# One-hots of 16 columns per VectorE instruction, rows for the second experts stored as two f16 halves, and another place for the first row list

### What does this kernel compute?

```python
x = attention(q, k, v, tau)          # over channels, C = 256; 2 x 5056 = 10112 rows
# first mixture: expert = argmax over 8 gates
x[mask] = gate_w * eom * (relu(x[mask] @ w1[e]) @ w2[e])
# second mixture: every expert takes exactly cap = N // 8 = 1264 rows
logits = x @ w_gate
order = np.argsort(-logits.flatten())
for idx in order:                    # best pairs first
    tok, e = idx // E, idx % E
    if assigned[tok] >= 0 or counts[e] >= cap:
        continue
    assigned[tok] = e; counts[e] += 1
out[mask] = relu(x[mask] @ w1[e]) @ w2[e]     # D = 256, F = 1024
```

### What does the change do?

The slot one-hots of 16 row columns are made by one tensor_tensor instruction (six for each list) in place of 86 tensor_scalar instructions; for that the constants are f16 and replicated, and the one-hots lie with the column index innermost, so that inverse() reads its operands with strides. The first experts' output rows are written to HBM as an f16 high and an f16 low half in the same 256 words: the high half by ScalarE as before, the low half by a new VectorE instruction for each tile in rows_mixed(). SyncE issues their stores in place of ScalarE. After the gather TensorE transposes the halves as f16 (twice as many transposes, into one bank), and one ScalarE instruction copies both; rows3_low() and its VectorE instruction are gone, and marked() moves to ScalarE. The first row list is made before the second phase begins, not during its first three digits. Some memsets move from the start of the routing into the first experts' loop, and items of one tile alternate between two banks for their output. The scheduler's estimates are changed too.

```diff
-HOT = 6
+HOT = 16
 HOTS = -(-NTS // HOT)
-LISTED = [(0, 5), (5, 10), (10, HOTS)]
-LIST_AT = {ph: (0, 1, 2) if ph == 1 else (1, 3, 5) for ph in range(1, PHASES)}
+LISTED = [(0, 2), (2, 4), (4, HOTS)]
+LIST_AT = {ph: (0, 0, 0) if ph == 1 else (1, 3, 5) for ph in range(1, PHASES)}
...
+        early = ph and LIST_AT[ph][-1] == 0
         if ph:
             routing.append(("off", "PE", 0.2, (ph - 1,)))
+        if early:
+            routing.append(("slots", "DVE", 1.3, (ph - 1,)))
+            for b in range(len(LISTED)):
+                inverse(ph - 1, b)
         routing.append(("best", "DVE", 4.6, (ph,)))
-        if ph:
+        if early:
+            routing.append(("rows", "DVE", 0.4, (ph - 1,)))
...
+    to_slot = [r.take(P * n, F16).rearrange("p (s j) -> p s j", j=n)
+               for n in (min(HOT, NTS - b * HOT) for b in range(HOTS))]
+    to_tile = r.take(NTS * TE, F16).rearrange("p (t i) -> p t i", t=TE)
+    valued = r.take(NTS * 2 * TE, F16).rearrange("p (v t i) -> p v t i", v=2, t=TE)
...
+    iota_s = attn[:, 0:P * HOT // 2].bitcast(F16).rearrange("p (s j) -> p s j", j=HOT)
+    iota_t = Room(arena, AWORDS - TW - NTS * TE // 2, AWORDS - TW).take(NTS * TE, F16).rearrange("p (t i) -> p t i", t=TE)
+    ident_h = sb("ident_h", [P, P], F16)
...
+        def x2_store(o):
+            v, nt = ITEMS[o]
+            e.wait_ge(s_x2, o + 1)
+            e.wait_ge(s_row2, o + 1)
+            e.dma_start(x2_dram.rearrange("(p i) w -> p i w", p=P)[:, v:v + nt, :],
+                        x2[o % 3][:, 0:nt, :]).then_inc(t_x2[o % 3], 16)
+        for i in range(NI + 4):
+            if i < NI:
+                xs_load(i)
+            if i >= 4:
+                x2_store(i - 4)
...
-            if i:
-                e.wait_ge(s_x2, i)
-                e.wait_ge(s_L, i)
+            free = i - 1 if i and ITEMS[i - 1][1] == 1 else i
+            if free:
+                e.wait_ge(s_x2, free)
...
-            for t, rows in tiles_of(g):
-                m = e.transpose(bank[6][:, t * P:t * P + rows], x3[g % 3][0:rows, t, h * P:(h + 1) * P],
-                                ident[0:rows, 0:rows])
+                e.wait_ge(s_x3split, KC * g + h)
+            for low in range(2):
+                for t, rows in tiles_of(g):
+                    m = e.transpose(turn_bank[:, low, t * P:t * P + rows],
+                                    row_half(x3[g % 3][0:rows, t], low)[:, h * P:(h + 1) * P], ident_h[0:rows, 0:rows])
             m.then_inc(s_x3T, 1)
...
-                m = e.matmul(rb[:, B_LIST + b * 2 * TE:B_LIST + (b + 1) * 2 * TE], to_slot[:, i, :],
-                             valued[:, i, :, :].rearrange("p v t -> p (v t)"), start=(i == lo), stop=(i == hi - 1))
+                m = e.matmul(rb[:, B_LIST + b * 2 * TE:B_LIST + (b + 1) * 2 * TE], to_slot[i // HOT][:, :, i % HOT],
+                             valued[:, :, :, i].rearrange("p v t -> p (v t)"), start=(i == lo), stop=(i == hi - 1))
...
-                    m = e.activation(x[:, t, 0:C], bank[4 + t][:, 0:C], ACT.Copy, scale=yc[:, 2, t:t + 1])
-                m.then_inc(s_x2, 1)
-                e.wait_ge(s_x2, o + 1)
-                e.wait_ge(s_row2, o + 1)
-                e.dma_start(x2_dram.rearrange("(p i) w -> p i w", p=P)[:, v:v + nt, :],
-                            x[:, 0:nt, :]).then_inc(t_x2[o % 3], 16)
+                    m = e.activation(row_half(x[:, t], 0), y_bank(o, t)[:, 0:C], ACT.Copy, scale=yc[:, 2, t:t + 1])
+                m.then_inc(s_y2high, 1)
...
-                e.activation(x3_16[g % 2][:, a:a + n], bank[6][:, 0:n], ACT.Copy).then_inc(s_x3high, 1)
+                e.activation(x3_16[g % 2].rearrange("p (l h n) -> p l h n", l=2, h=KC)[:, :, h, 0:n],
+                             turn_bank[:, :, 0:n], ACT.Copy).then_inc(s_x3split, 1)
...
+            e.wait_ge(s_y2high, o + 1)
+            for t in range(nt):
+                m = e.scalar_tensor_tensor(out=row_half(x[:, t], 1), in0=y_bank(o, t)[:, 0:C], scalar=yc[:, 2, t:t + 1],
+                                           in1=row_half(x[:, t], 0), op0=ALU.mult, op1=ALU.subtract)
+            m.then_inc(s_x2, 1)
...
-            for i in range(b * HOT, min((b + 1) * HOT, NTS)):
-                m = e.tensor_scalar(to_slot[:, i, :], iota_p, part_f[:, i:i + 1], None, ALU.is_equal)
-            m.then_inc(s_hots, 1)
+            n = min(HOT, NTS - b * HOT)
+            e.tensor_tensor(out=to_slot[b], in0=iota_s[:, :, 0:n],
+                            in1=part_f[:, b * HOT:b * HOT + n].unsqueeze(1).to_broadcast([P, P, n]),
+                            op=ALU.is_equal).then_inc(s_hots, 1)
...
-            e.wait_ge(s_x3high, KC * g + h + 1)
-            e.tensor_tensor(out=x16[:, (KC + h) * S:(KC + h) * S + n], in0=bank[6][:, 0:n], in1=x16[:, h * S:h * S + n],
-                            op=ALU.subtract).then_inc(s_x3low, 1)
```

More of the change, by code:

```diff
@@ L211, in second_stage @@
     clock, end = {"PE": 0.0, "DVE": 0.0, "ACT": 0.0, "POOL": 0.0}, {}
-    hop = 0.15
+    hop = 0.06
     def inverse(k, b):
-        routing.append(("inv", "PE", 1.9, (k, b)))
+        routing.append(("inv", "PE", 0.8, (k, b)))
     for ph in range(PHASES):
+        early = ph and LIST_AT[ph][-1] == 0
         if ph:
             routing.append(("off", "PE", 0.2, (ph - 1,)))
+        if early:
+            routing.append(("slots", "DVE", 1.3, (ph - 1,)))
+            for b in range(len(LISTED)):
+                inverse(ph - 1, b)
         routing.append(("best", "DVE", 4.6, (ph,)))
-        if ph:
+        if early:
+            routing.append(("rows", "DVE", 0.4, (ph - 1,)))
+        elif ph:
             routing.append(("slots", "DVE", 1.3, (ph - 1,)))
         for d_ in range(DIGITS):
[L224 to L227, removed]
+            for b in range(len(LISTED)) if ph and not early else ():
+                if LIST_AT[ph][b] == d_:
+                    inverse(ph - 1, b)
+            routing += [("above", "DVE", 1.75, (ph, d_)), ("count", "PE", 0.4, (ph, d_))]
+            if ph and not early and d_ == LIST_AT[ph][-1]:
                 routing.append(("rows", "DVE", 0.4, (ph - 1,)))
-            routing += [("cnt8", "DVE", 0.5, (ph, d_)), ("same", "PE", 0.2, (ph, d_)), ("full", "DVE", 0.2, (ph, d_)),
-                        ("one", "PE", 0.2, (ph, d_)), ("dig", "DVE", 0.5, (ph, d_))]
-        routing += [("sel", "DVE", 2.0, (ph,)), ("gts", "PE", 0.3, (ph,)), ("take", "DVE", 3.6, (ph,))]
+            routing += [("cnt8", "DVE", 0.45, (ph, d_)), ("same", "PE", 0.12, (ph, d_)), ("full", "DVE", 0.17, (ph, d_)),
+                        ("one", "PE", 0.12, (ph, d_)), ("dig", "DVE", 0.35, (ph, d_))]
+        routing += [("sel", "DVE", 2.6, (ph,)), ("gts", "PE", 0.3, (ph,)), ("take", "DVE", 3.6, (ph,))]
     for k in (PHASES - 1, PHASES):
@@ L261, in mlp_at @@
         if name == "turn":
-            need = [("gather", g)] + ([("xlow", g, 0)] if key[1] else [("xlow", g - 1, 1)] if g else [])
+            need = [("gather", g)] + ([("split", g, 0)] if key[1] else [("split", g - 1, 1)] if g else [])
         elif name == "hid":
             u = g * FC + key[1] - 4
-            need = [("xlow", g, 1)] + ([("low", u // FC, u % FC)] if u >= 0 else [])
+            need = [("split", g, 1)] + ([("low", u // FC, u % FC)] if u >= 0 else [])
         else:
@@ L277, in place_mlp @@
         if name == "turn":
-            emit("xhigh", "ACT", 0.6, key, done)
-            lows.append(("xlow", 0.6, key, clock["ACT"] + hop))
             if key[1] == 0:
-                lows.append(("mark", 0.2, (g,), 0.0))
+                emit("mark", "ACT", 0.2, (g,), end["gather", g])
+            emit("split", "ACT", 0.95, key, done)
         elif name == "hid" and key[2]:
@@ L324, in second_stage @@
             if name == "slots":
-                fill += [("tens", 0.9, (key[0], b), clock["R"]) for b in range(3)]
-                fill += [("hots", 0.6, (key[0], b), clock["R"]) for b in range(HOTS)]
+                fill += [("tens", 0.6, (key[0], b), clock["R"]) for b in range(3)]
+                fill += [("hots", 1.4, (key[0], b), clock["R"]) for b in range(HOTS)]
             gathers()
@@ L468, in program @@
     same_m, one_set, one_all = r.take(P, F16), r.take(P, BF16), r.take(P, BF16)
-    dc_i, dc_p, iota_p = r.take(P), r.take(P), r.take(P, F16)
+    dc_i, dc_p = r.take(P), r.take(P)
     offs = r.take(7 * 16).bitcast(I32)
@@ L482, in program @@
     key, open_i, pbest, owner, gt, taken = (r.take(NTS) for _ in range(6))
-    tie, rank, mine, place, idle = (r.take(NTS) for _ in range(5))
+    tie, rank, mine, place, idle, index_f = (r.take(NTS) for _ in range(6))
     slot_i, slot_t, slot_p = (r.take(NTS).bitcast(I32) for _ in range(3))
-    tile_f, part_f, index_i = r.take(NTS), r.take(NTS), r.take(NTS)
+    tile_f, part_f, index_i = r.take(NTS, F16), r.take(NTS, F16), r.take(NTS, F16)
     pref_b = r.take(EX, BF16)
@@ L494, in program @@
     r = Room(arena, 6144, AWORDS - TW)
-    to_slot = r.take(NTS * P, F16).rearrange("p (i s) -> p i s", i=NTS)
```

(110 more changed lines are left out.)

5 lines of the change are left out of this document (removed).

### What does the profiler show before the change?

The page is one execution under the profiler, slowest core; times in us unless marked ns, Lnnn a source line. Parts: engine busy times, 40 slices in busy tenths (PEclk is TensorE's granted clock), DMA queues, the critical chain, the costliest instruction groups (busy, mean ns, idle before and its releaser), DMA issues.

```text
span 1516.4 us, 29503 instructions
## 1 busy us (share of the span) xinstructions
PE 1246.4 (82%) x10115; PEld 989.6 (65%) x10115; DVE 1065.5 (70%) x3390; ACT 500.1 (33%) x1114; POOL 312.9 (21%) x324
## 2 busy tenths in 40 slices
PE   7795897459999999999998217857979797988997
PEld 6683895348888888887887114544747474756676
DVE  5699437857667777676544797979897989895332
ACT  4445214313444444445433002212222222322332
POOL 5415324620000000000000003131324132413331
PEclk9896658769999999999999557979999999989999
DMA  8694726233545555455110011212121112231110
GB/s 294 213 385 168 294 108 238 90 105 126 189 154 186 184 189 186 164 192 185 47 40 27 4 56 39 77 36 80 49 78 53 74 49 78 61 122 46 42 49 24
DMA packets 59707, 181.19 MB, mean 119 GB/s; under 512 B 8656, under 2 KB 22864, under 8 KB 56496
## 3 DMA queue, kind: packets, MB, share of 16 engines
q1 hardware_dynamic: 41328, 136.72, 26.0%
q0 software_dynamic: 11472, 31.24, 6.3%
q10 hardware_dynamic: 6768, 11.36, 2.0%
HBM read 128.38 MB, written 50.91 MB: 118 GB/s over the span
## 4 chain that ended last, share of the span: by engine, by line
PE 38%; DVE 31%; issue 5%; ACT 3%; DMA 1%; POOL 1%; ACTq 0%; POOLq 0%; DVEq 0%; SPq 0%
PE bank L837 10%; PE bank L857 10%; PE bank L917 9%; DVE arena L1688 8%; PE bank L899 6%; DVE arena L1511 3%; DVE W L1734 3%; DVE arena L1197 3%; DVE arena L1461 2%; PE bank L884 1%; PE bank L941 1%; ACT arena L1102 1%; DVE W L1727 1%; PE bank L824 1%; DVE arena L1427 1%
## 5 line engine op out<-in xcount | busy, mean ns | idle before, releaser
L837 PE MATMUL bank<-arena,W 128*128 128x256 f16 (+1 forms) x2256 | 241.7, 266 | 20.9 <-DVE arena L1427 20.9
L857 PE MATMUL bank<-W,arena 128*128 x2064 | 239.9, 276 | 1.9 <-ACT arena L1089 1.9
L837 PEld LDWEIGHTS bank<-arena,W 128*128 x2256 | 207.1, 98 | 52.3 <-issue 26.2
L917 PE MATMUL bank<-W 128*128 128x256 f16 (+1 forms) x1920 | 237.6, 283 | 0.0
L899 PE MATMUL bank<-W 128*128 128x512 f16 (+1 forms) x1152 | 222.9, 346 | 9.5 <-DVE W L1734 8.5
L857 PEld LDWEIGHTS bank<-W,arena 128*128 128x128 f16 x2064 | 200.9, 98 | 32.3 <-issue 2.1
L917 PEld LDWEIGHTS bank<-W 128*128 128x128 f16 (+1 forms) x1920 | 191.1, 104 | 24.9 <-DVE W L1734 0.6
L1461 DVE SCALAR_TENSOR_TENSOR arena<-bank,arena 128x512 f16<-128x512 f32 (+1 forms) x188 | 115.2, 640 | 122.1 <-ACT arena L1071 122.0
L899 PEld LDWEIGHTS bank<-W 128*128 128x128 f16 x1152 | 108.2, 98 | 91.7 <-DVE W L1734 12.0
L1734 DVE SCALAR_TENSOR_TENSOR W<-bank,W 128x512 f16<-128x512 f32 (+1 forms) x192 | 109.3, 591 | 73.7 <-ACT W L1120 73.0
L1925 POOL DMA_INDIRECT W<-rows_mixed,row_of x80 | 86.6, 1082 | 355.5 <-DVE row_of L1705 272.8
(11 more groups left out here) (277 smaller groups left out, 1477.1 us busy)
## 6 DMA issues: line engine op xcount, KB each, us to landing
arena<-w SPq DMA_DIRECT2D x64, 512.0 KB, 3.8
w_halves<-arena SPq DMA_DIRECT2D x32, 512.0 KB, 5.0
W<-w_halves SPq DMA_DIRECT2D x8, 2048.0 KB, 8.7
W<-w SPq DMA_DIRECT2D x6, 2048.0 KB, 11.7
arena<-rows_by_expert SPq DMA_DIRECT2D x39, 258.0 KB, 3.8
rows_mixed<-arena ACTq DMA_DIRECT2D x39, 258.0 KB, 2.1
arena<-vT SPq DMA_DIRECT2D x9, 1024.0 KB, 5.5
W<-q SPq DMA_DIRECT2D x14, 640.0 KB, 4.6
```

The lines of the kernel that those rows point to most:

```text
L837: m = e.matmul(bank[c // 2][:, (c % 2) * 2 * P:(c % 2) * 2 * P + n], expert_w(i, wl * KC * FF + k_ * FF + c * P, P), x16[:, (xl * KC + k_) ...
L857: m = e.matmul(bank[4 + t][:, 0:CE], h[:, a:a + P], expert_w(i, W2H + (2 * c + wl) * CE, CE), start=(c == 0 and wl == 0 and hl == 0), stop ...
L917: m = e.matmul(yb[0:rows, 0:C], h2[:, a:a + rows], wb[:, 2 * HW + (2 * c + wl) * C:2 * HW + (2 * c + wl + 1) * C], start=(c == 0 and hl == ...
```

### How fast was the old version?

| what | us |
|---|---|
| median of 3 runs (1514.11 to 1518.44) | 1516.43 |
| the profiled execution's own time | 1518.14 |
| its span in the profile | 1516.4 |
| TensorE (PE) busy, of the span | 1246.4 (82%) |
| VectorE (DVE) busy | 1065.5 (70%) |
| ScalarE (ACT) busy | 500.1 (33%) |
| 400 to 700 us (first experts): PE / DVE / ACT busy | 285.97 / 210.33 / 137.85 |
| 840 to 880 us (first phase of the routing): PE / DVE busy | 10.22 / 31.62 |
| 880 to 1516 us: PE busy, sum of its eight stretches | 514.9 |

### What happened to the run time?

Slower: a run takes 1.3% more time than it did.

The changed kernel took 1536.85 us (median of 4 runs, 1534.18 to 1538.93) beside 1516.35 us for the kernel before: a ratio of 1.0134, with a 95% interval of 1.011 to 1.0159. It is 1.3% slower, which is clear of the noise though small, where a gain of about 63 us was forecast.

A forecast was written before the change was run, and what follows sets the result against it. TensorE's work was taken as the floor, VectorE's lateness costing 4 to 10% above it. Transposes from 900 us plus about 550 us gave 1450; with 3 us charged for the first experts, 1453 us, in 8 of 10 cases 1428 to 1484.

The forecast's parts named there:

- the charge of 3 us for the first experts: First experts: about 0.8 us more VectorE work and a wait for ScalarE per item, charged at 3 us in all.
- forecast 21 us earlier: Start of the second phase: cheaper one-hots and no digit ahead of the list let gathers and transposes begin about 21 us earlier.
- forecast at 550 us: Second stage from about 900 us: 515 us of TensorE work less some 12, at 0.91 busy, ending at 1450.
- VectorE's relief: Middle of the second stage: VectorE loses about 6.5 us of one-hots and 3 us of low halves per list.
- The better clock: TensorE: earlier warm-up of the clock was said to help a little, with no size given.
- The way to the other side: Strided one-hot loads: 0.1 us more on each of 688, 70 us for TensorE; with first-expert stalls, 1525 us; slower had chance 0.05.
- The claim that TensorE is then the limit alone: Middle of the second stage: with VectorE relieved by some 11 us in each 67 us phase, TensorE is the limit.
- the two terms of the second stage: Start: transposes about 21 us earlier; middle: about 550 us from 900 to 1450, limited by TensorE.

### Why was the prediction wrong?

- The main cause. SyncE's queue issues the store of the mixed rows (the first experts' output rows) ahead of the stores of the weight halves, and waits there for VectorE to finish the item. That wait holds the halves' stores back, ScalarE waits for their buffers, and the next item's relu, VectorE and TensorE wait behind it. With the store moved behind the halves, and nothing else changed, the kernel went from 1536.85 to 1460.09 us. With only the store moved to SyncE in the kernel before, it went from 1516.65 to 1570.31 us.
- The step that failed was the charge of 3 us for the first experts. It compared VectorE's new work (0.8 us per item, 0.9 measured) with VectorE's idle time (90 of 300 us) and stopped there. The start of the routing moved by 60.5 us instead. The busy share of VectorE was read rightly and was not the question; the move of the store to SyncE was described in the change and never followed through: what stands behind it in that queue, and who waits for that. Once the queue is in order, the first experts take no longer than before: the routing starts at 826.5 us against 838.8.
- The clock made the loss larger. Of the 60.5 us, 39.7 are idle time of TensorE, and 20.8 are the same matmuls taking longer after such waits: from 380 us to the start of the routing TensorE was busy for 453.1 us at a granted clock of 0.93, and for 432.3 us at 1.00 before. With the store in its better place it was 432.2 us at 1.00.
- Counted from the start of the routing, the first transposes of gathered rows were forecast 21 us earlier, because the one-hots would be cheaper and no digit would stand ahead of the first list: 16.7 us measured (82.6 to 65.9). The one-hots took 6.24 us, less than the 8.3 forecast at most, but the second phase's reductions, best_open(), still stand between the one-hots and the list and end at 956.1 us, while the list's matmuls had ended at 953.6. The prediction saw that no digit was ahead of the list and missed these reductions, which are worth about 2.5 of the missing 4.3 us.
- The time from these transposes to the end was forecast at 550 us: TensorE's work of 503 us at a busy share of 0.91. It was 571.1 us, against 595.0 before, so 24 us gained where 45 were expected. VectorE's relief was right (51.8 us of one-hots instead of 116.4, and the second to seventh phases began 66.5 us apart instead of 74.6, which the prediction had taken as 67), and so was the share: TensorE was busy for 520.9 of the 571.1 us, 0.912. The mis-sized term is the work. It was 506.9 us in that stretch before, and the lists' matmuls in it grew from 18.8 to 40.0 us, as their loads take 163 instead of 99 ns and the other operand is strided too. That this is most of the missing 21 us is argued from these rows. The clock matters as well: with the store in its better place, and the same list matmuls, this stretch took 561.4 us, at a granted clock of 0.96 instead of 0.94. The better clock that the prediction counted on a little did not come in the changed kernel: it was 0.94 before, too.
- The way to the other side, a time of 1525 us, named the stride as the risk, at 0.1 us per load and 70 us, together with a stall per item in the first experts that it neither priced nor traced to a cause. The stride is real at 0.064 us per load and about 24 us of TensorE's time, and is not what made the kernel slower. The stall is.
- The claim that TensorE is then the limit alone was too strong. With the slots' one-hots laid out so that VectorE took 3445 instead of 1107 ns for each instruction, 112 us more in that stage, the kernel took 82 us longer, although VectorE had been idle for 104 us of it.
- The forecast of 1453 us lies 7 us from the 1460.09 us of the kernel with the store in its better place. That is partly luck: there the first experts were 12.3 us faster than before instead of 3 us slower, while the two terms of the second stage fell short. The rows say where the 12.3 us lie, though not which part of the change brought each. TensorE waits for the rows' low halves for 7.7 instead of 17.3 us (ScalarE, which had waited 13.6 us for its own copies so that it could issue their store, issues none now) and no longer 1.9 us for an output bank (the banks now alternate), and its last result is followed by the first reduction of the routing after 2.6 instead of 3.4 us (some memsets are gone from there).

### What carries over to other kernels?

When a transfer moves to another engine's queue, write down that queue's order around its new place: each wait in it is now also a wait of everything behind it, and those transfers may hold buffers of a loop that has nothing to do with the moved one. An issuing engine whose own work costs nothing can still stall the kernel; look at the waits of its queue, not at its busy time. A stall can also cost more than its own length, where TensorE's clock falls in it (here 39.7 us of idle time came with 20.8 us of slower matmuls). Put transfers whose data are ready first ahead of those that wait for the end of an item. A long wait at the right place is harmless: with the store behind the halves SyncE still waited 108 us for it.

The Trainium skill, page "DMA: Bandwidth & Descriptors", section "Anatomy of one DMA — SWDGE (gpsimd) path", states that DMA engines do not wait on semaphores and that any such wait happens on the issuing sequencer before dispatch; by that rule a ready store behind a waiting one is not yet known to any DMA engine. That section is about transfers which GpSimd issues, and here SyncE issues them. The trace agrees for SyncE's queue: halves that were ready at 559.2 us were issued at 566.03 us, right behind the store of the mixed rows at 565.66.

### What did the runs show of the hardware?

- The same comparison of 2048 f16 elements took 1217 ns (median) when all innermost dimensions were adjacent, and 3820 ns when one operand's innermost was strided by 32 bytes and the other's a broadcast. For the tiles' one-hots, 860 elements with an f32 operand that was a broadcast innermost took 1049 ns before, and 600 ns after, all f16 and adjacent. The Trainium skill, page "VectorE: DVE Perf Modes", section "Mode 2×_1P — pack two bf16 into one 32-bit read", asks for 16-bit types with a step of one for two results in each cycle; the pair of 1049 and 600 ns agrees with that, and the step from 1217 to 3820 ns, a factor of 3.1, is larger than the factor of two it would explain.
- TensorE's load of 128 by 128 f16 weights took 163 ns at a stride of 32 bytes (in 80 of each 86 loads) and 99 ns without. With the weights adjacent and only the other operand of these matmuls strided, by 172 bytes, it took 113 ns.
- TensorE's granted clock was 0.66 in the 8.07 us after it had waited 6.8 us in the first experts; 48 matmuls took these 8.07 us, and the next 48 of the line 5.24 us, when the clock was back at 1.00 (587.35 to 604.3 us).
- Transposing two f16 halves in place of one f32 tile left TensorE's work even: 23.4 us busy for 136 f32 transposes before (0.172 us each), 26.4 us for 312 f16 ones after (0.169 us a pair).
